# Routing steps moved within the mixing stage, one result bank for the experts, and fewer waits in the recurrent loop

**Profile.** One profiled execution on the slowest core, in us unless ns is written; L12 is line 12 of the kernel. 1 busy time (PEld: TensorE's weight loads), 2 busy tenths in 40 slices (PEclk: granted clock), 3 DMA queues, 4 the chain that ended last, 5 costly groups with the idle time before them and its releaser, 6 DMA issues.

```text
span 939.0 us, 54053 instructions
## 1 busy us (share of the span) xinstructions
PE 919.0 (98%) x24653; PEld 713.8 (76%) x24654; DVE 475.2 (51%) x1026; ACT 250.4 (27%) x527; POOL 255.7 (27%) x231
## 2 busy tenths in 40 slices
PE   6999999999999999999999999999999999999997
PEld 5888999999999985555555555568888888888885
DVE  5477777877777642645355355363343222222220
ACT  0234444444444431202203103102212121212220
POOL 6344555455545551000020020020250111111011
PEclk9899999999999998999999999999999999999999
DMA  4265554444444321960110110239221111011100
GB/s 117 78 199 167 150 160 126 153 128 119 130 140 134 93 71 41 316 181 1 51 43 1 51 43 0 78 99 338 61 101 41 32 36 34 24 29 35 29 30 4
DMA packets 61397, 86.01 MB, mean 92 GB/s; under 512 B 22706, under 2 KB 40958, under 8 KB 61344
## 3 DMA queue, kind: packets, MB, share of 16 engines
q1 hardware_dynamic: 37232, 63.30, 22.1%
q10 hardware_dynamic: 21088, 13.32, 5.4%
q0 software_dynamic: 3024, 8.72, 2.6%
HBM read 72.47 MB, written 14.45 MB: 93 GB/s over the span
## 4 chain that ended last, share of the span: by engine, by line
PE 97%; issue 1%; DMA 1%; ACT 0%; DVE 0%; POOL 0%; SPq 0%; DVEq 0%; POOLq 0%; ACTq 0%
PE ps_D L1586 14%; PE ps_D L282 8%; PE ps_G L1568 6%; PE ps_E L1568 6%; PE ps_B L294 6%; PE ps_E L1072 5%; PE ps_A L282 4%; PE ps_B L206 3%; PE ps_G L1575 3%; PE ps_D L1107 3%; PE ps_D L1044 3%; PE ps_E L1070 3%; PE ps_G L206 3%; PE ps_E L206 2%; PE ps_D L1146 2%; PE ps_A L1049 2%
## 5 line engine op out<-in xcount | busy, mean ns | idle before, releaser
L1586 PE MATMUL ps_D<-room,hT 128*128 x496 | 138.9, 433 | 0.0
L1586 PEld LDWEIGHTS ps_D<-room,hT 128*128 128x128 f32 x496 | 91.9, 190 | 34.8
L1529 POOL DMA_INDIRECT out<-y,token x31 | 34.8, 1121 | 255.1 <-DVE y L1694 184.7
L638 POOL DMA_INDIRECT sorted_rows<-rows,slot x24 | 23.8, 993 | 236.9 <-DVE slot L630 230.8
L1694 DVE TENSOR_SCALAR y<-ps_D,x_in 128x320 f32<-128x320 f32 x31 | 17.1, 550 | 125.5 <-PE ps_D L1586 125.5
L1630 ACT ACTIVATE hT<-ps_G 128x512 f32<-128x512 f32 x31 | 18.6, 599 | 216.6 <-PE ps_E L1575 216.6
L1677 DVE COPY w_own<-room 128x1024 f32 x62 | 44.3, 720 | 63.1 <-PE ps_G L1568 34.5
L1326 DVE STREAM_TRANSPOSE room<-room 128x256 f32<-128x256 f32 x96 | 42.3, 441 | 51.8 <-ACT room L1215 51.8
L1568 PEld LDWEIGHTS ps_G<-xTt,w_own 128*128 128x128 f32 x496 | 60.0, 192 | 5.3 <-issue 0.8
L1568 PE MATMUL ps_G<-xTt,w_own 128*128 128x128 f32 x496 | 60.6, 275 | 0.6 <-ACT hT L1630 0.6
L1568 PE MATMUL ps_E<-xTt,w_own 128*128 128x128 f32 x496 | 60.5, 275 | 0.0
(11 more groups left out here) (256 smaller groups left out, 1773.7 us busy)
## 6 DMA issues: line engine op xcount, KB each, us to landing
room<-in_moe_w SPq DMA_DIRECT2D x8, 1280.0 KB, 14.0
room<-in_moe_w SPq DMA_DIRECT2D x8, 1024.0 KB, 10.4
room<-in_vt SPq DMA_DIRECT2D x24, 320.0 KB, 3.2
room<-in_kb SPq DMA_DIRECT2D x46, 160.0 KB
x_in<-sorted_rows ACTq DMA_DIRECT2D x27, 161.0 KB, 2.3
room<-in_vo SPq DMA_DIRECT2D x24, 160.0 KB, 3.3
room<-in_rg SPq DMA_DIRECT2D x48, 80.0 KB
room<-in_r SPq DMA_DIRECT2D x48, 80.0 KB
```

The lines of the kernel that those rows point to most:

```text
L1529: pool.indirect_dma_start(out=self.out[:, :], out_offset=bass.IndirectOffsetOnAxis(ap=side.token[:, u:u + 1], axis=0), in_=side.y[:, u % 2 ...
L1586: mm = pe.matmul(self.ps_y[:, u % 2], side.hT[:, u % 2, f, :], self.weights.w2[:, bass.ds(e, 1), f, :], start=(f == 0), stop=(f == self.NF ...
```

**Starting point.**

| | before |
|---|---|
| time, median of 3 runs | 940.78 us (939.67 to 943.15) |
| profiled execution: time, span | 940.78 us, 939.0 us |
| PE busy | 919.0 us, 98% |
| PE weight loads busy | 713.8 us, 76% |
| DVE busy | 475.2 us, 51% |
| ACT busy | 250.4 us, 27% |
| POOL busy | 255.7 us, 27% |
| chain that ended last | PE 97%, issue 1%, DMA 1% |

**Task.**

```python
def _attn_ref(r, k, v, w, a, b):             # B, H, S, D = 4, 8, 768, 40
    for t in range(S):
        y[:, :, t] = np.einsum('bhd,bhde->bhe', rt, state)
        Sa = np.einsum('bhde,bhe->bhd', state, at)
        state_decay = state * wt[:, :, None, :] - np.einsum('bhd,bhe->bhde', Sa, bt)
        state = state_decay + np.einsum('bhd,bhe->bhde', vt, kt)

def _moe_ref(x, w_in, w_spatial, b_spatial, w_out):   # x (4, 768, 320), d_ff 1024
    h = np.maximum(x @ w_in, 0.0)
    u, v = (h[..., :d_ff // 2], h[..., d_ff // 2:])
    v_n = (v - mu) / np.sqrt(var + 1e-06)
    v_s = np.einsum('ts,bsd->btd', w_spatial, v_n) + b_spatial[None, :, None]
    return ((u * v_s) @ w_out).astype(np.float32)

def _moe2_ref(x, w_gate, w_local, w1, w2):    # 8 experts, F = 1024
            fresh_e = int(np.argmax(logits[b, s]))
            if s == 0 or local_gate[b, s] < 0.5:
                e = fresh_e
            else:
                e = prev_e if prev_e >= 0 else fresh_e
            ...
            h = np.maximum(x[b, s] @ w1[e], 0.0)
            out[b, s] = p[e] * (h @ w2[e])
```

**Patch.** Five edits. In the mixing loop `count` moves from behind product 7 to behind product 8, `place` from behind gate 8 to behind gate 10, and `first_tiles`, in the last batch, from behind gate 12 to directly behind `place`. The result of `project` has one PSUM bank in place of two, and so PE waits for the eviction of the tile just before, not of the one before that. The wait for the second cleared region leaves the recurrent loop and stands once ahead of it. The first count on `solve_d` is given by ACT, not by SP.

```diff
-                sp.sem_inc(solve_d, LEAD)
                 load_w(0)
...
                 def outputs_state(now):
-                    pe.wait_ge(cleared_v, 2)
                     pe.wait_ge(cleared_g, 2)
                     pe.wait_ge(fT_d, now)
...
-                pe.wait_ge(cleared_v, 1)
+                pe.wait_ge(cleared_v, 2)
                 with nc.Fori(1, CHUNKS + LEAD, engines=[pe.engine], head_slot={pe.engine: 0}) as now:
...
                         gated.mix(pe, b, j)
                         if j == 4:
                             routing.turn_back(pe, b - 1)
-                        if j == 7:
+                        if j == 8:
                             routing.count(pe, b - 1)
...
+                act.sem_inc(solve_d, LEAD)
                 act.sem_inc(fT_d, LEAD)
...
                                 routing.weigh(dve, b - 1)
-                            if j == 8:
+                            if j == 10:
                                 routing.place(dve, b - 1)
-                            if j == PRODUCTS - 2 and b == BATCH - 1:
-                                routing.first_tiles(dve)
+                                if b == BATCH - 1:
+                                    routing.first_tiles(dve)
...
-        self.ps_y = D[:, :, 0:DM]
+        self.ps_y = D[:, 0, 0:DM]
...
-        pe.wait_ge(self.y_out, self.FREE + t - 1)
+        pe.wait_ge(self.y_out, self.FREE + t)
         pe.wait_ge(self.h_out, self.FREE + 2 * t + 2)
         for f in range(self.NF):
-            mm = pe.matmul(self.ps_y[:, u % 2], side.hT[:, u % 2, f, :], self.weights.w2[:, bass.ds(e, 1), f, :],
+            mm = pe.matmul(self.ps_y, side.hT[:, u % 2, f, :], self.weights.w2[:, bass.ds(e, 1), f, :],
...
-        dve.tensor_scalar(side.y[:, u % 2, :], self.ps_y[:, u % 2], side.x_in[:, u, DM:DM + 1], None,
+        dve.tensor_scalar(side.y[:, u % 2, :], self.ps_y, side.x_in[:, u, DM:DM + 1], None,
                           ALU.mult).then_inc(self.y_out, 1)
```

**After the run.** Slower: a run takes 0.97% more time than it did.

The kernel after the change takes 949.89 us (948.82 to 950.54, median of 4 runs), the kernel before in the same comparison 940.85 us (939.67 to 943.15): 9.0 us more, a ratio of 1.0097 with a 95% interval of 1.0075 to 1.0118. The side forecast was right, and the size was about half of what came (945.2 us, 4.4 us more); 949.89 us lies above the range of 942.8 to 947.4 us.

A forecast was written before the change was run, and what follows sets the result against it. The prediction took PE, busy 98% of the span, to bound the kernel. It summed 940.8 + 4.7 (idle PE before the output products) - 0.3 (recurrent loop) = 945.2 us, range 942.8 to 947.4 us.

The forecast's parts named there:

- side forecast: Whole kernel: slower by 0.47%, 945.2 us; chance 0.45 of slower by over 0.5%, 0.50 of within 0.5%.
- The idle time: End of the last batch's mixing: gate 12 ends late, so PE idles about 4.7 us before the output products.
- The single result bank: Expert products: one bank costs nothing, as DVE evicts in 0.55 us during PE's over 4 us of hidden layer.
- The start and the fewer waits in the loop: Start: nothing visible; recurrent loop: one constant PE wait fewer in each of 25 passes, 0.3 us saved in all.
- The forecast rival: Recurrent loop: if PE's sequencer paces it, 0.2 us back in each of 25 passes, 5 us, giving 940.5 us.
- The scattered rows: Last batch's output products: rows scattered some 5 us later still arrive before PE has done the fourth output product.

**Why the prediction had the side right and the size wrong.**

The main cause of the outcome is the order of DVE's work at the end of the last batch's mixing. (Gate n is DVE's intake of mixing product n; PE's first output product needs gate 12.) With both routing routines behind gate 10, gate 12 ends late, and PE, which bounds the kernel, stands idle for 4.66 us ahead of the output products; with its clock at half after that, it loses another 2.5 us. With the three routing moves alone the kernel took 951.82 us against 943.42 us (ratio 1.0093), and the full change has 1.0097.

**The idle time: right.** The prediction put `place` and `first_tiles` between gate 10 and gate 11, and reckoned that PE would finish products 11 to 13 on time and then wait about 4.7 us for gate 12. The trace after the change shows 4.66 us, ended by DVE's last operation of gate 12, and the first output product 4.82 us later against the start of the mixing. All of it reached the end, as forecast: with the clock held at full (below) the time was still 5.2 us above the kernel before (948.65 against 943.42 us).

**The missed term: PE's clock after the wait.** The step that failed is "about 4.7 us of idle PE" as the whole price: the prediction has no term for what the idle time does to the work behind it, and took every later duration from rows at full clock. The granted clock fell from 1.00 to 0.50 (2.4 to 1.2 GHz) while PE was idle, and the first four output products took 11.57 us in place of 9.04 us: 2.5 us more. With the routing moves alone it was 11.94 us, 2.9 us more. When PE was given seven unread products during the wait of that run, the output products started at the same point, the clock stayed at 1.00, they took 9.15 us, and the time fell from 951.82 to 948.65 us. This run shows that the low clock follows from PE's idleness, and not from the traffic or the late start, which were the same. In the Trainium skill, TensorE: Matmul & The Clock Gate, section "What's actually happening", the same is put so: "the default state is throttled, and activity releases the throttle." The traces agree here: the clock was at 0.50 behind PE's idle time and at 1.00 again after some 5 us of output products. The price is that of the two levels, a pass every 0.55 us at half clock and every 0.28 us at full.

**The single result bank: wrong by one place.** The prediction said that it costs nothing, because PE has over 4 us of hidden layer between two expert products. That holds for all tiles but the last, which has no hidden layer ahead of it. There PE stands idle 0.81 us while DVE takes the result out (0.55 us), and the two last products span 9.95 us in place of 8.88 us. With the single bank alone the same gap stood in the same place, while the time (ratio 1.0006, 0.9991 to 1.0021) can't tell 0.9 us from nothing.

**The start and the fewer waits in the loop: right that they cost nothing.** With only these edits (the first count given by ACT, the wait for the second cleared region once ahead of the loop), a pass takes 13.18 us as before. PE's first product begins at 2.85 us and not 2.26 us, because PE now waits for the second cleared region (done at 2.14 us) before its first pass, but the last mixing begins within 0.1 us of where it did. The whole was 0.9984 of the kernel before (0.9974 to 0.9995), so this part is no cause of the slowdown; why it came out 1.3 us shorter, and not 0.3 us, is open. The forecast rival, 5 us back from the loop, did not happen.

**The scattered rows: right only because another wait covered them.** The prediction let the late scatter pass as harmless. In the full change it is, since the output products themselves start late. With `place` alone behind gate 10, PE waited 3.83 us ahead of the third output product, for ACT, which may write the rows of that buffer only when the scatter has read them (ratio 1.0059). With `first_tiles` alone behind gate 10, it waited 2.99 us for gate 12 (ratio 1.0053). Each move by itself starts one wait of 3 to 4 us; together they overlap and give 4.66 us, not 6.8 us.

**The sum.** From the start of the last mixing to the experts' first hidden product the kernel takes 49.32 us and took 41.97 us: 7.35 us more, of which 4.66 idle, 2.53 clock, and 0.16 the overlap of one product's end with the start of the next (624.43 against 624.26 us before), which the wait breaks up. The last pair of products adds 1.07 us. That makes 8.4 us of the 9.0 us measured; the other 0.6 us is less than the spread of the kernel before (939.67 to 943.15 us) and has no cause shown. Put into the prediction's own sum, with nothing for the loop, these terms give 940.8 + 4.7 + 2.5 + 1.1 = 949.1 us. In the profiled pair the last mixing already started 3.4 us later (599.65 against 596.27). That is not laid to the change: the five kernels with the old start and the old loop (each routing move or all of them, with or without the unread products, and the single bank) started it between 597.82 and 599.65 us, and the one with the new start and loop at 596.35 us.

**What to carry to other kernels.**

A small routine on an engine that is mostly idle is free behind the last result that the bounding engine waits for, or where the next such result has slack ahead of it, as `place` behind gate 8 had; before moving it, write down for each later wait of that engine what must have ended, both what it computes from and what frees the buffers it writes. Price a new gap of TensorE as its length plus, at the dear end, some work behind it at half clock: here 3.0 to 4.7 us of idle time ahead of the output products cost 1.7 to 2.9 us more in four runs of four. When a double buffer is given up because other work hides the eviction, look at the last iteration, where that work is missing.

**What the runs showed of the hardware that was not expected.**

The clock's response to an idle time is not fixed by its length. In the recurrent loop all eight traces have a wait of 2.6 to 3.6 us near 73 us. Before the change the clock went on at 1.00 behind it; after the change, with code for the pass that differs in one dropped wait, the products behind it ran at half clock. The wait and a later product of the same pass, from the timelines, before the change and then after:

```profile
72.31 0.81 PE L1118 MATMUL ps_B<-room 64*40 64x32 f32 x64 [2.69 <-ACT room L1215]
...
73.70 1.10 PE L1044 MATMUL ps_D<-room 128*128 128x128 f32 x8
```

```profile
74.97 1.29 PE L1116 MATMUL ps_B<-room 64*40 64x32 f32 x64 [2.66 <-issue]
...
77.27 1.97 PE L1043 MATMUL ps_D<-room 128*128 128x128 f32 x8
```

That pass took 15.93 us before (67.77 to 83.70) and 18.52 us after (70.46 to 88.98), 2.6 us more for the same wait. The edits do not explain it. Of the five kernels with the loop as it was before, four had half clock behind this wait too: with waits of 2.76 to 3.57 us their passes took 17.57 to 18.35 us, 1.6 us more than the wait and a pass of 13.18 us together. The fifth, with the single bank, had none (wait 2.83 us, pass 16.07 us). So the kernel before, as profiled, had one of the two cheap passes of the eight.

The fall can also come behind the wait. With the start and loop edits alone the wait was 2.61 us, and the product right behind it took 0.82 us as at full clock; the second took 1.30 us and the third 1.97 us (1.10 us before), and the pass 17.35 us. With `first_tiles` alone behind gate 10, PE worked again from 630.80 us and the granted clock was 1.00 from 629 to 631 us and 0.70 from 631 to 633 us. Whoever reads only the first product behind a gap misses it.

One profile of each kernel is therefore not enough to lay 2 or 3 us to a change. Ahead of the output products, all four waits that PE spent idle, of 2.99, 3.83, 4.66 and 4.66 us, brought the half clock.
